# The mixed score step on halves of the array, interleaved with the third step's scores

### What is the reference?

```python
scores = q @ k.T / 8                   # batch 4, heads 12, seq 448, head_dim 64
scores = cap * tanh(scores / cap)
attn = exp(scores); attn /= attn.sum(-1)
x = attn @ v                           # -> 1792 tokens x 768
h = max(x @ w1, x @ w2, x @ w3) @ w_out
out = (silu(h @ w_gate) * (h @ w_val)) @ w_out2
```

### What was edited?

The mixed step's scores are computed with 64-row matmuls too, six instead of three, and are issued between the six of the third step, in a new function `last_scores`. Both heads' mixed matmuls add into the same bank; those of head 0 come behind a wait (`mixed_half`) for the last one of head 1. The mixed step's scores thereby stand ahead of the straight values of steps 0 and 1, and `last_scores` waits for the tanh of the same pair's step 1 (`tanh_done, a`; `scores` of step 2 waited for step 0's). The tiles of tanh and exp are three in a ring for steps 0 and 1, and one fixed tile for steps 2 and 3. On ScalarE the order of tanh and exp stays 0, 1, 2, 3, and a_hi stands ahead of the tanh of step 2, no longer behind its exp.

```diff
-NP = 5
+NP = 3
+        prob_last = sb("prob_last", [P, 3, SEQ])
...
+            def score_term(a, h, n, to, start, stop):
+                g, c = divmod(a, CH)
+                keys, queries = ((qk_hi, qk_hi), (qk_hi, qk_lo), (qk_lo, qk_hi))[n]
+                rows = slice(h * HEAD_DIM, (h + 1) * HEAD_DIM)
+                first = SEQ + c * KEYS
+                return nc.tensor.matmul(to, keys[rows, g % 2, first:first + KEYS], queries[rows, g % 2, 0:SEQ],
+                                        start=start, stop=stop)
+
+            def last_scores(g):
+                a = CH * g + 2
+                pe.wait_ge(qk_split, g + 2)
+                pe.wait_ge(tanh_done, a)
+                mixed_to = score_banks(a + 1)[:, 0, 0:SEQ]
+                for n in range(3):
+                    mixed = score_term(a + 1, 1, n, mixed_to, n == 0, False)
+                    score_term(a, 0, n, score_banks(a)[:, 0, 0:SEQ], n == 0, n == 2)
+                mixed.then_inc(mixed_half, 1)
+                score_term(a, 1, 0, score_banks(a)[:, 1, 0:SEQ], True, False)
+                pe.wait_ge(mixed_half, g + 1)
+                for n in range(1, 3):
+                    score_term(a + 1, 0, n - 1, mixed_to, False, False)
+                    last = score_term(a, 1, n, score_banks(a)[:, 1, 0:SEQ], False, n == 2)
+                last.then_inc(score_done, 1)
+                score_term(a + 1, 0, 2, mixed_to, False, True).then_inc(score_done, 1)
...
             for g in range(ALL_PAIRS):
-                scores(CH * g + 2)
+                last_scores(g)
                 straight_first(g)
-                scores(CH * g + 3)
                 if g + 1 < ALL_PAIRS:
                     scores(CH * (g + 1))
                 crossed(g)
...
+            def tanh_of(a):
+                g, c = divmod(a, CH)
                 act.wait_ge(score_done, a + 1)
-                if a >= NP:
-                    act.wait_ge(value_done, a - NP + 1)
+                if c < 2 and 2 * g + c >= NP:
+                    before, step = divmod(2 * g + c - NP, 2)
+                    act.wait_ge(value_done, CH * before + step + 1)
+                elif c >= 2 and g > 0:
+                    act.wait_ge(value_done, CH * g)
...
-            for a in range(STEPS):
-                weigh(a)
-                g, c = divmod(a, CH)
-                if c == 0 and g in HI_AT:
-                    weights_hi(HI_AT[g])
-                if c == 2 and x_split(g) is not None:
+            for g in range(ALL_PAIRS):
+                for c in range(2):
+                    tanh_of(CH * g + c)
+                    exp_of(CH * g + c, prob_of(CH * g + c), 1)
+                    if c == 0 and g in HI_AT:
+                        weights_hi(HI_AT[g])
+                if x_split(g) is not None:
                     operand_hi(*x_split(g))
+                tanh_of(CH * g + 2)
+                exp_of(CH * g + 2, prob_of(CH * g + 2), 1)
+                tanh_of(CH * g + 3)
+                exp_of(CH * g + 3, prob_of(CH * g + 3), 1)
```

More of the change, by code:

```diff
@@ L302, in build @@
         half_done = sem("half_done")
+        mixed_half = sem("mixed_half")
         value_done = sem("value_done")
@@ L355, in score_banks, with prob_of @@
             return acc[:, 2 * (a % 2):2 * (a % 2) + 2, :]
+        def prob_of(a):
+            g, c = divmod(a, CH)
+            if c < 2:
+                return prob[:, (2 * g + c) % NP, :, :]
+            return prob_last[:, 0:2, :] if c == 2 else prob_last[:, 2:3, :]
         def value_banks(g):
@@ L781, in scores @@
                     for h in range(2):
-                        rows = slice(h * HEAD_DIM, (h + 1) * HEAD_DIM)
-                        last = nc.tensor.matmul(score_banks(a)[:, h, 0:SEQ], keys[rows, g % 2, first:first + KEYS],
-                                                queries[rows, g % 2, 0:SEQ], start=(n == 0), stop=(n == 2))
+                        last = score_term(a, h, n, score_banks(a)[:, h, 0:SEQ], n == 0, n == 2)
                 last.then_inc(score_done, 1)
+            def score_term(a, h, n, to, start, stop):
[5 more added lines that the diff above has]
+                                        start=start, stop=stop)
@@ L796, in value_products @@
                     last = nc.tensor.matmul(value_banks(g)[:, h, 0:SEQ], v_one[rows, g % NV, first:first + P],
-                                            prob[rows, a % NP, n, :], start=(c == 0 and not crossed),
+                                            prob_of(a)[rows, n, :], start=(c == 0 and not crossed),
                                             stop=(c == CH - 1))
@@ L916, in _, with exp_of @@
         def _(act):
-            def weigh(a):
+            def tanh_of(a):
+                g, c = divmod(a, CH)
                 act.wait_ge(score_done, a + 1)
-                if a >= NP:
-                    act.wait_ge(value_done, a - NP + 1)
-                heads = slice(0, 1 if a % CH == CH - 1 else 2)
-                nc.scalar.activation(prob[:, a % NP, heads, :], score_banks(a)[:, heads, 0:SEQ], ACT.Tanh,
+                if c < 2 and 2 * g + c >= NP:
[3 more added lines that the diff above has]
+                    act.wait_ge(value_done, CH * g)
+                heads = slice(0, 1 if c == CH - 1 else 2)
+                nc.scalar.activation(prob_of(a), score_banks(a)[:, heads, 0:SEQ], ACT.Tanh,
                                      scale=tanh_scale[:, 0:1]).then_inc(tanh_done, 1)
-                act.wait_ge(tanh_done, a + 1)
-                nc.scalar.activation(prob[:, a % NP, heads, :], prob[:, a % NP, heads, :], ACT.Exp,
-                                     scale=cap[:, 0:1]).then_inc(exp_done, 1)
+            def exp_of(a, probs, steps):
+                act.wait_ge(tanh_done, a + steps)
+                nc.scalar.activation(probs, probs, ACT.Exp, scale=cap[:, 0:1]).then_inc(exp_done, steps)
             def weights_hi(n):
```

### What did one profiled run look like?

The page is one execution under the profiler, slowest core; times in us unless marked ns, Lnnn a source line. Parts: engine busy times, 40 slices in busy tenths (PEclk is TensorE's granted clock), DMA queues, the critical chain, the costliest instruction groups (busy, mean ns, idle before and its releaser), DMA issues.

```text
span 971.1 us, 14738 instructions
## 1 busy us (share of the span) xinstructions
PE 965.4 (99%) x4956; PEld 825.1 (85%) x4956; DVE 717.8 (74%) x927; ACT 531.1 (55%) x950; POOL 651.2 (67%) x604
## 2 busy tenths in 40 slices
PE   8999999999999999999999999999999999999998
PEld 4555555579999999999999999999999999999997
DVE  5999999955765898883378885646589788238884
ACT  7999999934442555544344464434355544335540
POOL 2577779999997677656556497555487664656651
PEclk9999999999999999999999999999999999999999
DMA  8999989988575324336433985333333433643355
GB/s 251 273 293 302 300 289 300 323 293 299 164 219 171 107 82 138 107 98 196 146 110 111 326 274 152 106 108 111 99 115 98 122 107 92 204 144 108 112 155 171
DMA packets 125946, 174.20 MB, mean 179 GB/s; under 512 B 14256, under 2 KB 122800, under 8 KB 125872
## 3 DMA queue, kind: packets, MB, share of 16 engines
q1 hardware_dynamic: 125728, 173.14, 57.8%
q10 hardware_dynamic: 144, 0.11, 0.0%
HBM read 133.79 MB, written 39.42 MB: 178 GB/s over the span
## 4 chain that ended last, share of the span: by engine, by line
PE 99%; ACT 0%; DMA 0%; DVE 0%; issue 0%; DVEq 0%; ACTq 0%
PE acc L872 79%; PE acc L796 13%; PE acc L783 5%; PE acc L777 2%; DMA qk_raw<-qk_in 0%; ACT prob L925 0%; ACT prob L922 0%; PE acc L765 0%; DVE acc L1239 0%; DVE sig L1155 0%; DVE u L1246 0%; DVE sig L1250 0%; DVEq L228 0%; DVEq L1248 0%; ACTq L918 0%
## 5 line engine op out<-in xcount | busy, mean ns | idle before, releaser
L709 POOL TENSOR_TENSOR w_lo<-whole,w_hi 128x384 fp32r<-128x384 f32 x420 | 464.0, 1129 | 240.9 <-ACT w_hi L930 240.5
L872 PE MATMUL acc<-a_hi,w_hi 128*128 128x448 f32 x882 | 322.3, 365 | 0.0
L872 PE MATMUL acc<-a_hi,w_lo 128*128 128x448 f32 x882 | 322.1, 365 | 0.0
L872 PE MATMUL acc<-a_lo,w_hi 128*128 128x448 f32 x882 | 322.1, 365 | 0.0
L930 ACT ACTIVATE w_hi<-whole 128x384 fp32r<-128x384 f32 x420 | 201.8, 516 | 78.5 <-DMA whole<-w_in 42.9
L872 PEld LDWEIGHTS acc<-a_hi,w_hi 128*128 128x128 f32 x882 | 165.6, 188 | 13.9 <-issue 0.7
L872 PEld LDWEIGHTS acc<-a_hi,w_lo 128*128 128x128 f32 x882 | 165.6, 188 | 13.1
L872 PEld LDWEIGHTS acc<-a_lo,w_hi 128*128 128x128 f32 x882 | 165.6, 188 | 13.1
L943 ACT ACTIVATE b_hi<-b_whole 128x448 fp32r<-128x448 f32 x126 | 70.3, 574 | 145.5 <-DVE b_whole L1149 65.9
L796 PE MATMUL acc<-prob,v_one 64*128 64x448 f32 x672 | 138.6, 537 | 0.9 <-ACT prob L925 0.9
L872 PE MATMUL acc<-b_lo,w_hi 128*128 128x448 f32 x378 | 138.1, 365 | 0.0
(11 more groups left out here) (68 smaller groups left out, 1013.3 us busy)
## 6 DMA issues: line engine op xcount, KB each, us to landing
whole<-s_store SPq DMA_DIRECT2D x240, 192.0 KB, 2.4
whole<-w_in SPq DMA_DIRECT2D x180, 192.0 KB, 2.4
raw_w<-w_in SPq DMA_DIRECT2D x24, 768.0 KB, 6.6
s_store<-raw_w SPq DMA_DIRECT2D x24, 768.0 KB, 7.6
qk_raw<-qk_in SPq DMA_DIRECT2D x23, 480.0 KB, 5.7
part_store<-sig SPq DMA_DIRECT2D x24, 224.0 KB, 3.1
sig<-part_store SPq DMA_DIRECT2D x24, 224.0 KB, 3.5
out<-sig SPq DMA_DIRECT2D x23, 224.0 KB, 2.7
```

Source lines behind the costliest of these rows:

```text
L709: nc.gpsimd.tensor_tensor(w_lo[:, n % RING, :], whole[:, n % RING, :], w_hi[:, n % RING, :].bitcast(F32), ALU.subtract).then_inc(w_lo_done, 1)
L872: last = nc.tensor.matmul(bank(q, BANK_OF[i]), w[:, n % RING, cols], m[:, i, c, :], start=(i < 4 and c == 0 and t == 0), stop=(c == KCH - ...
```

### What were the times without the change?

| | before |
|---|---|
| median time | 973.13 us |
| the profiled execution's own time | 972.91 us |
| its span in the trace | 971.1 us |
| PE busy, whole span | 965.4 us, 99% |
| ACT busy, whole span | 531.1 us, 55% |
| window 24 to 100 us: PE, DVE, ACT busy | 76.00, 72.27, 73.42 us of 76.00 |
| window 100 to 205 us: PE, DVE, ACT busy | 104.93, 100.95, 95.74 us of 105.00 |
| granted clock in these windows | 1.00 |
| w_hi on ACT (L930), mean of one | 516 ns |
| a_hi on ACT (L943) in the attention, mean of one | 559 ns |
| 64-row score matmul acc<-qk_hi,qk_lo (L783), mean of one | 361 ns |

### Did it help?

New time over old: 1.0031, so close to no change.

The changed kernel takes 975.79 us (median of 11 runs, 974.16 to 977.01) against 972.83 us for the kernel before, measured beside it. The ratio is 1.0031, with a 95% interval of 1.002 to 1.0041: 3.0 us slower, clear of noise, and well inside 2%. Three of the ten runs of the kernel before fell into a slower state at about 987.7 us and are left out of the ratio.

The account below looks back on a forecast made before the run. TensorE was taken to bound the attention, with ScalarE nearly full and tied into a loop of 8.1 to 8.2 us. Fourteen pairs losing about 0.1 us and ten about 0.6 us made 7 us: 980 us, range 970 to 987.

Parts of the forecast that it names:

- the sum for a pair: Attention loop per pair of heads: 1.6 + 6.37 + 0.1 to 0.2 us, claimed as 8.1 to 8.2 us.
- ScalarE's chain: Between the third step's scores and the next block: three tanh, two exp of 896 columns, both short ones, 6.37 us.
- TensorE's block of scores: Twelve half-array matmuls of the third and mixed steps on TensorE: 0.4 + 0.6 + 0.6 = 1.6 us.
- handing over: Term of the loop between TensorE's block and ScalarE's instructions: 0.1 to 0.2 us.
- A w_hi: On ScalarE in ten pairs, 0.52 us standing in the loop; those ten pairs lose about 0.6 us.
- as much as both steps now: The new block's 1.6 us on TensorE equals the third and mixed steps before the change, so nothing is gained there.
- the wait for head 1: Inside the block: one matmul stands alone, a weight load is exposed, second half starts about 0.6 us after head 1's last term.
- three slots of 0.20 us: In the block, half-array matmuls run side by side in three slots, 0.20 us a slot, before one stands alone.
- the whole array's way in and out: In the mixed step before the change, about 0.4 us for going to the whole array and back, which the change removes.
- the case in which the kernel isn't slower: If the wait for head 1 costs no gap and w_hi hides, the pair falls to ScalarE's own sum: about 971 us.

### Why was the prediction wrong?

The forecast was 980 us, 7 us slower; measured were 3.0 us slower (975.79 us against 972.83 us, ratio 1.0031, interval 1.002 to 1.0041). The time lay inside the range of 970 to 987 us and the direction held, but the loss was forecast at more than twice its size, and one of its two sources wasn't forecast at all.

The step that failed is the sum for a pair. It had ScalarE's chain from the tanh of step 2 to that of the next step 1 at 6.37 us, and with TensorE's block of scores at 1.6 us and 0.1 to 0.2 us for handing over a loop of 8.1 to 8.2 us, against 8.07 us a pair before. The chain measured 6.18 us, and with 1.65 us from the block's start to the tanh and 0.11 us from the chain's end to the next block the loop is 7.93 us. On TensorE's own path the block measured 1.46 us and not 1.6 us, which gives the same 7.93 us. A w_hi was put on top at 0.52 us and cost 0.41 us. Those sizes were too large; a term was missing too: the first pair, where the new wait finds nothing to hide behind. The two errors have opposite signs and partly cancelled, by luck: with the start's loss added the forecast would have been about 982 us, further off.

**The main cause of the slowdown: ScalarE's chain is tied into a loop with TensorE's new block, and w_hi stands in the loop.** A pair of heads has four steps of scores, 0 to 3, of which the last is the mixed one; the block is the twelve interleaved score matmuls of steps 2 and 3. It gives the third step's scores late (their tanh starts 1.65 us behind the block) and waits for the tanh of step 1, and between these ScalarE runs without a gap. The ten pairs in which ScalarE also makes a w_hi take 8.34 us, not 8.07 us as before; the w_hi puts all of its 0.41 us into them. With the ten w_hi moved behind the exp of step 1, to where ScalarE waits for the block anyway, the first eight such pairs took 7.92 to 8.07 us, and the attention ended 2.54 us earlier (201.95 us, not 204.49 us). From 131 us on that kernel's pairs waited for VectorE instead (7.94 to 8.17 us). With the mixed step back on the whole array in the new place, all pairs took 8.08 us, w_hi or not, and the kernel 972.72 us against 972.78 us before. This part of the mechanism was predicted.

**Second cause, missed: the start.** The prediction took the loop for every pair alike and didn't look at the first. There the block's wait for step 1's tanh can't hide behind earlier values. TensorE sat idle for 2.4 us, its granted clock was then about 0.5 from 9 to 12 us, and the first crossed values came 1.5 us late. With the first pair alone in the old order the clock stayed at 1.00 and the attention ended 1.85 us earlier; with the idle filled by other matmuls and the wait kept it ended 1.02 us earlier, so at least that much is the clock. Behind idles of 0.85 us in the kernel before, and of 1.10 us with the mixed step back on the whole array, it stayed at 1.00. The Trainium skill, TensorE: Matmul & The Clock Gate, section Why this matters for your kernels, warns that longer idle gaps between bursts of matmuls send the clock back to its lower level; this case's trace agrees in kind, 0.50 behind an idle of 2.4 us, which is a shorter gap than those it warns of.

**Wrong in size: TensorE's block.** The prediction gave the twelve half-array matmuls 1.6 us, "as much as both steps now", so that nothing was gained. They took 1.46 us, which is the 0.14 us by which an ordinary pair became shorter (7.93 us, not 8.07 us). Of the wait for head 1 the mechanism was right: the weight load behind it came 0.42 us after the last term of head 1 started, when that matmul, 0.36 us long, had left the array. The Trainium skill, TensorE: Matmul & The Clock Gate, section Single matmul latency, gives a warm bf16 matmul over the whole array the time of its columns and about 175 ns for leaving the array. That is an estimate of 0.36 us for 448 columns, and the 64-row score matmuls in the trace of before had 361 ns. What was over-counted is what comes with it and behind it: from the start of that last term to the values it was 0.94 us, and the prediction had 0.6 + 0.6 = 1.2 us. It had the weight load exposed in full and three slots of 0.20 us for the five matmuls left. In the trace the next matmuls start 0.43 us after that last term (133.48 us), and the five take 0.51 us: two slots, of 0.31 and 0.20 us, and the fifth runs beside the first value matmul at 133.99 us. Against that stood about 0.1 us at the block's beginning that the prediction left out (0.52 us to the last term of head 1, not 0.4 us).

**Wrong in size: ScalarE's chain.** The prediction summed the lengths of the records, three tanh and two exp of 896 columns and two short ones, to 6.37 us. From the first start (134.19 us) to the last end (140.37 us) it is 6.18 us, because an exp's record of 1.045 us overlaps the next instruction: the distance from exp to tanh is 0.95 us. In the same way w_hi costs 0.41 us from start to start, not the 0.52 us of its record.

So an ordinary pair was expected at about 0.1 us more than before and came out 0.14 us shorter, a pair with w_hi at about 0.6 us more and came out 0.27 us longer. The sum by what was measured: ten pairs with w_hi lose 10 x 0.27 = 2.7 us, twelve others gain 12 x 0.14 = 1.7 us, the start loses 1.5 us. That makes 2.5 us, which is how late the last pair's predecessor is. The attention ended 2.90 us later: 0.4 us come in the last pair. With the mixed step on the whole array in the new place the last pair was 0.3 us longer too, so most of this goes with the new place; why was not looked into.

**What held:** a pair with w_hi lost, and lost through the loop. The gain of the 64-row matmuls was taken to be the whole array's way in and out, about 0.4 us a pair, given back by the wait between the heads. The trace shows most of it given back and 0.14 us left. The prediction also named the case in which the kernel isn't slower, that w_hi hides, at about 971 us. With w_hi moved and the first pair in the old order the attention ended 1.09 us earlier than before the change (200.50 us, not 201.59 us); a whole kernel at 971 us was not measured, and from 131 us on VectorE, which the prediction left out, needed about 8.1 us a pair.

### What carries over to other kernels?

When two engines each fill nearly the whole period, don't only compare their sums: draw the shortest cycle of waits between them, and ask what on either engine stands inside it. Work inside the cycle costs its full length (w_hi: 0.41 us), work beside it hides in the wait (the same w_hi one exp later: about 0.1 us while VectorE still had room). Look at the third engine as well: once the loop was shorter, VectorE's 8.1 us a pair became the limit. Cost the chains from start to start, not by the lengths of overlapping records, and cost the first turn of a loop by itself, where nothing hides the new wait and the clock may fall behind it.

### What did the runs show of the hardware?

- An idle of TensorE of 2.4 us, once, was followed by a granted clock of 0.50 from about 9.1 us to about 12.5 us, in each of the two profiled kernels whose start had that wait and nothing in its place; with ten matmul instructions in its place it was 1.00. Behind single idles of 0.85 and 1.10 us at the start of two other kernels it was 1.00.
- Going from 64-row matmuls to whole-array ones and back costs about 0.4 us a pair in this order (the mixed step of three whole-array terms took 1.0 us, a step of three 64-row terms 0.6 us), and it is the same where the whole-array step stands directly behind 64-row scores: 8.08 us a pair against 8.07 us.
- A wait of TensorE for its own matmul, through a semaphore, let the next weight load start 0.42 us after that matmul's start, with a record of 0.36 us: the hand-over itself is about 0.06 us.
